# Fused local attention and gated MLP in fp32: each group of tokens in two phases, the down product with 128 rows and token tiles as stationary operand

## The edit

A group now has two phases. First come all 12 slots of up products, still as 9 pairs on two 64-row arrays, with three pairs of PSUM banks in place of two. All 12 high and 12 low feature blocks stay in SBUF. Then come four token tiles of the down product: for each tile and feature block a 128x128 block of the features is the stationary operand, and the matmuls move 384 columns of `[high | low]` weights for the high part and 192 columns of high weights for the low part. A tile has the tokens on the partitions, so no transposes of the output are left; ScalarE copies one half of the sums, VectorE adds the other, into the output tile. The attention steps are placed anew: 6 in the slots, 7 in the first two tiles. The attention is transposed with 128 rows after the third tile, its tail doubled on chip by VectorE in place of a DMA, and the transposed tiles have one buffer in place of two. The weights are loaded and split in three column blocks, `w_out` last.

```diff
-CONV_IN_SLOT = [2, 0, 1, 1, 1, 2, 2, 1, 2, 1, 0, 0]
-XT_SLOT = 10
-OT_SLOT = 4
-DOWN_IN_SLOT = [(-3, -2), (-1,), (), (0,), (1,), (2,), (3,), (4,), (5,), (6,), (7,), (8,)]
-RING = 4
+CONV_IN_SLOT = [0, 0, 0, 1, 1, 0, 1, 1, 0, 1, 1, 0]
+CONV_IN_TILE = [4, 3, 0, 0]
+XT_TILE = 2
+READY = 10
+BANKS = 3
+RING = 3
...
-        hid_hi = [sb(f"hid_hi{i}", [P, GCOLS], F32R) for i in range(RING)]
-        hid_lo = [sb(f"hid_lo{i}", [P, GCOLS], F32R) for i in range(RING)]
+        hid_hi = [sb(f"hid_hi{i}", [P, GCOLS], F32R) for i in range(MT)]
+        hid_lo = [sb(f"hid_lo{i}", [P, GCOLS], F32R) for i in range(MT)]
...
+        gate_ps = [ps[:, 2 * i * 512:(2 * i + 1) * 512] for i in range(BANKS)]
+        value_ps = [ps[:, (2 * i + 1) * 512:(2 * i + 2) * 512] for i in range(BANKS)]
+        down_ps = [ps[:, i * 512:i * 512 + 2 * D] for i in (6, 7)]
+        main_ps, tail_ps = gate_ps[BANKS - 1], value_ps[BANKS - 1]
...
+            def transposes(g):
+                pe.wait_ge(conv_steps, (g + 1) * NC)
+                for t in range(GT):
+                    last = nc.tensor.transpose(main_ps[:, t * P:(t + 1) * P], attn_main[:, t, :], ident[:])
                 last.then_inc(xt_ready, 1)
+                for t in range(GT):
+                    last = nc.tensor.transpose(tail_ps[:, t * P:(t + 1) * P], attn_tail[:, t, :], ident[:])
+                last.then_inc(xt_ready, 1)
...
-                elif j > 0 and not (first and j < 2):
-                    pe.wait_ge(hid_done, q - 1)
+                if j >= BANKS:
+                    pe.wait_ge(hid_done, q - BANKS + 1)
...
-            def down(n, j, first=False):
-                pe.wait_ge(hi_done, slot(n, j) + 1)
-                main_hi, main_lo, tail = (down_w[:, j, i * P:(i + 1) * P] for i in range(3))
-                for w, x, sums, opens in ((main_hi, hid_hi, down_main, True), (main_lo, hid_hi, down_main, False),
-                                          (tail, hid_hi, down_tail, True), (main_hi, hid_lo, down_main, False),
-                                          (tail, hid_lo, down_tail, False)):
-                    for h in range(2):
-                        rows = slice(h * HALF, (h + 1) * HALF)
-                        last = nc.tensor.matmul(sums[h], w[rows], x[j % RING][rows, :],
-                                                start=opens and j == 0, stop=x is hid_lo and j == MT - 1)
+            def down_tile(n, t, first):
+                dst = down_ps[t % 2]
+                rows = slice(t * P, (t + 1) * P)
+                if not (first and t < 2):
+                    pe.wait_ge(tile_added, GT * n + t - 1)
+                for blocks in (range(0, READY), range(READY, MT)):
+                    for j in blocks:
+                        if t == 0:
+                            pe.wait_ge(hi_done, slot(n, j) + 1)
+                        nc.tensor.matmul(dst, hid_hi[j][:, rows], down_w[:, j, :], start=j == 0, stop=False)
+                    for j in blocks:
+                        if t == 0:
+                            pe.wait_ge(lo_done, slot(n, j) + 1)
+                        last = nc.tensor.matmul(dst[:, 0:D], hid_lo[j][:, rows], down_w[:, j, 0:D],
+                                                start=False, stop=j == MT - 1)
+                last.then_inc(tile_done, 1)
...
+                for j in range(MT):
+                    up(n, j, first)
+                for t in range(GT):
+                    down_tile(n, t, first)
+                    if t == XT_TILE and not final:
+                        transposes(n + 1)
...
+            def copy_half(n, t, first):
+                act.wait_ge(tile_done, GT * n + t + 1)
+                nc.scalar.copy(out_half[t % 2][:], down_ps[t % 2][:, D:2 * D]).then_inc(half_copied, 1)
...
+            def add_out(n, t, par, stores):
+                dve.wait_ge(half_copied, GT * n + t + 1)
+                ins = nc.vector.tensor_tensor(out_sb[par][:, t * D:(t + 1) * D], down_ps[t % 2][:, 0:D],
+                                              out_half[t % 2][:], ALU.add)
+                ins.then_inc(tile_added, 1)
...
+                hid_low(n, MT - 1)
+                for t in range(GT):
+                    step = conv_steps_of(n, par, final, step, CONV_IN_TILE[t])
+                    add_out(n, t, par, half)
+                    if t == XT_TILE and not final:
+                        split_xt(n + 1)
```

More of the change, by code:

```diff
@@ L176, in weight_pieces @@
                     yield up_raw[c][:, cols], up_hi[c][:, cols], up_lo[c][:, cols]
[L177 to L198, removed]
+            yield down_raw[:], down_w[:, :, 0:D], down_w[:, :, D:2 * D]
         def softmax_tiles(g, count):
@@ L206, in softmax_tiles @@
             return w, st, spread
[L208 to L224, removed]
         @block.sync
@@ L375, in up @@
-            def up(n, j, par, first, final):
+                    last = nc.tensor.transpose(tail_ps[:, t * P:(t + 1) * P], attn_tail[:, t, :], ident[:])
+                last.then_inc(xt_ready, 1)
+            def up(n, j, first):
                 gate, value = slice(0, HALF), slice(HALF, P)
-                if j == 0:
-                    pe.wait_ge(xt_hi_done, 2 * n + 1)
-                    pe.wait_ge(xt_split, 2 * n + 2)
                 if first and j * P % WCOLS == 0:
-                    k = j * P // WCOLS
-                    pe.wait_ge(weights_lo, CHUNKS * (k + 1) + 2 * (k > 0))
-                q, b = slot(n, j), bank(j)
+                    pe.wait_ge(weights_lo, CHUNKS * (j * P // WCOLS + 1))
+                q, b = slot(n, j), j % BANKS
@@ L385, in up @@
                 cols = slice(j * P, (j + 1) * P)
-                if j in (OT_SLOT + 1, XT_SLOT + 1):
-                    pe.wait_ge(hid_done, q)
-                elif j > 0 and not (first and j < 2):
-                    pe.wait_ge(hid_done, q - 1)
-                if j == OT_SLOT + 2 and not first:
-                    pe.wait_ge(out_copied, n)
-                own, last, other = (0, 1), (2, 2), (1, 0)
-                for chunks in (own, other, last):
-                    if chunks == last and j == OT_SLOT and not first:
-                        pe.wait_ge(hid_done, q)
-                        pe.wait_ge(tail_added, n)
-                    if chunks == last and j == XT_SLOT and not final:
-                        pe.wait_ge(hid_done, q)
-                        pe.wait_ge(conv_steps, (n + 2) * NC)
+                if j >= BANKS:
+                    pe.wait_ge(hid_done, q - BANKS + 1)
@@ L402, in up @@
+                own, last, other = (0, 1), (2, 2), (1, 0)
+                for chunks, x in ((own, xt_main), (last, xt_tail), (other, xt_swap)):
                     for wt, part in ((up_hi, 0), (up_lo, 0), (up_hi, 1)):
-                        if j == 0 and chunks == other and wt is up_hi:
+                        if j == 0 and wt is up_hi and x is xt_swap:
                             pe.wait_ge(xt_swapped[part], 32 * (n + 1))
-                        if j == 0 and chunks == last and wt is up_hi and part == 0:
-                            pe.wait_ge(xt_doubled, 16 * (n + 1))
@@ L407, in up @@
-                        x = {own: xt_main, other: xt_swap, last: xt_tail}[chunks][par][:, part, :]
-                        opens = chunks == own and wt is up_hi and part == 0
-                        ends = chunks == last and part == 1
-                        g = nc.tensor.matmul(gate_ps[b], wt[chunks[0]][gate, cols], x[gate],
+                        elif j == 0 and wt is up_hi:
+                            ready = 2 * n + (1 if x is xt_main else 2)
+                            pe.wait_ge(xt_split if part else xt_hi_done, ready)
@@ L411, in up @@
+                        opens = x is xt_main and wt is up_hi and part == 0
+                        ends = x is xt_swap and part == 1
+                        g = nc.tensor.matmul(gate_ps[b], wt[chunks[0]][gate, cols], x[gate, part, :],
                                              start=opens, stop=ends)
-                        v = nc.tensor.matmul(value_ps[b], wt[chunks[1]][value, cols], x[value],
+                        v = nc.tensor.matmul(value_ps[b], wt[chunks[1]][value, cols], x[value, part, :],
@@ L435, in group @@
-            def group(n, par, first=False, final=False):
-                for j in range(MT):
-                    up(n, j, par, first, final)
-                    if j == OT_SLOT and not first:
-                        out_transposes(n - 1)
-                    if j == XT_SLOT and not final:
-                        transposes(n + 1, 1 - par)
-                    for k in DOWN_IN_SLOT[j]:
-                        if k >= 0:
-                            down(n, k, first)
-                        elif not first:
-                            down(n - 1, MT + k)
+            def down_tile(n, t, first):
+                dst = down_ps[t % 2]
+                rows = slice(t * P, (t + 1) * P)
+                if first and t == 0:
+                    pe.wait_ge(weights_lo, CHUNKS * WC + 1)
```

(107 more changed lines are left out.)

194 lines of the change are left out of this document (50 added, 144 removed).

## The computation

```python
w = softmax(weight_gen, axis=-1)                 # (4, 4096, 8 heads, 7 taps)
attn[b, s, h*24+g] = sum_k w[b, s, h, k] * x_pad[b, s + k, h*24+g]   # causal window of 7 tokens
x = attn.reshape(16384, 192)
gate = x @ w_gate                                # 192 x 1536
value = x @ w_val                                # 192 x 1536
out = (gate * sigmoid(gate) * value) @ w_out     # 1536 x 192
```

## Baseline

| | kernel before |
|---|---|
| time, median of 3 | 1414.55 us |
| time of the profiled execution | 1414.63 us |
| its span | 1412.9 us |
| PE (matmul) busy | 1305.5 us, 92% |
| PEld (weight load) busy | 1034.1 us, 73% |
| DVE (VectorE) busy | 1022.9 us, 72% |
| ACT (ScalarE) busy | 568.3 us, 40% |
| POOL (GpSimd) busy | 52.9 us, 4% |
| DMA, mean | 54 GB/s |
| granted TensorE clock, mean | 0.989 |

### One profiled run, no edit

The page is one execution under the profiler, slowest core; times in us unless marked ns, Lnnn a source line. Parts: engine busy times, 40 slices in busy tenths (PEclk is TensorE's granted clock), DMA queues, the critical chain, the costliest instruction groups (busy, mean ns, idle before and its releaser), DMA issues. The chain is left out here.

```text
span 1412.9 us, 29494 instructions
## 1 busy us (share of the span) xinstructions
PE 1305.5 (92%) x11520; PEld 1034.1 (73%) x11520; DVE 1022.9 (72%) x1468; ACT 568.3 (40%) x1082; POOL 52.9 (4%) x42
## 2 busy tenths in 40 slices
PE   0978889999999999999999999999999999999997
PEld 0766767777777777777777777777777777777776
DVE  8778876777767677777777777777777676777763
ACT  3244334343444334344434344434444443444433
POOL 7210100000000000000000000000000000000000
PEclk9999999999999999999999999999999999999999
DMA  9111011101111110111111112111011112101110
GB/s 267 44 51 51 23 51 61 61 25 47 61 61 50 61 56 16 61 61 59 52 61 30 43 61 61 50 61 61 14 58 61 61 50 61 37 36 61 33 23 23
DMA packets 25828, 76.68 MB, mean 54 GB/s; under 512 B 4048, under 2 KB 7120, under 8 KB 25680
## 3 DMA queue, kind: packets, MB, share of 16 engines
q1 hardware_dynamic: 25808, 76.43, 17.8%
HBM read 38.66 MB, written 12.58 MB: 36 GB/s over the span
## 5 line engine op out<-in xcount | busy, mean ns | idle before, releaser
L520 ACT ACTIVATE silu<-ps 128x512 f32<-128x512 f32 x384 | 230.1, 599 | 805.9 <-PE ps L410 803.2
L665 DVE TENSOR_TENSOR hid<-ps,silu 128x512 f32<-128x512 f32 x384 | 265.1, 690 | 357.6 <-PE ps L412 182.9
L410 PE MATMUL ps<-xt_tail,up_hi 64*128 64x512 f32 x768 | 310.1, 404 | 53.0 <-DVE attn_tail L603 27.7
L431 PE MATMUL ps<-hid_hi,down_w 64*128 64x512 f32 x2304 | 333.8, 395 | 0.0
L410 PE MATMUL ps<-xt_main,up_hi 64*128 64x512 f32 x768 | 306.1, 399 | 14.1 <-DVE hid L665 10.9
L412 PE MATMUL ps<-xt_tail,up_hi 64*128 64x512 f32 x768 | 310.1, 404 | 0.0
L412 PE MATMUL ps<-xt_main,up_hi 64*128 64x512 f32 x768 | 306.2, 399 | 0.0
L410 PE MATMUL ps<-xt_swap,up_hi 64*128 64x512 f32 x768 | 301.7, 393 | 0.1
L412 PE MATMUL ps<-xt_swap,up_hi 64*128 64x512 f32 x768 | 301.8, 393 | 0.0
L622 DVE TENSOR_TENSOR hid_lo<-hid,hid_hi 128x512 fp32r<-128x512 f32 x384 | 280.7, 731 | 0.1
L431 PEld LDWEIGHTS ps<-hid_hi,down_w 64*128 64x128 f32 x2304 | 214.6, 187 | 41.2
(11 more groups left out here) (63 smaller groups left out, 1819.0 us busy)
## 6 DMA issues: line engine op xcount, KB each, us to landing
slab<-in_x SPq DMA_DIRECT2D x30, 960.0 KB
xt_swap<-xt_main SPq DMA_DIRECT2D x128, 128.0 KB, 2.3
out<-out_sb SPq DMA_DIRECT2D x32, 384.0 KB, 2.3
xt_tail<-xt_tail SPq DMA_DIRECT2D x32, 256.0 KB, 3.0
probs<-in_weight_gen SPq DMA_DIRECT2D x1, 3136.0 KB, 12.1
slab<-in_x SPq DMA_DIRECT2D x2, 840.0 KB
up_raw<-in_moe_w_gate SPq DMA_DIRECT2D x12, 96.0 KB, 6.7
up_raw<-in_moe_w_val SPq DMA_DIRECT2D x12, 96.0 KB, 6.6
```

The costliest lines, as they stand in the source:

```text
L410: g = nc.tensor.matmul(gate_ps[b], wt[chunks[0]][gate, cols], x[gate], start=opens, stop=ends)
L431: last = nc.tensor.matmul(sums[h], w[rows], x[j % RING][rows, :], start=opens and j == 0, stop=x is hid_lo and j == MT - 1)
L520: nc.scalar.activation(silu[j % 2][:], gate_ps[bank(j)], ACT.Silu).then_inc(silu_done, 1)
L665: nc.vector.tensor_tensor(hid[j % RING][:], value_ps[bank(j)], silu[j % 2][:], ALU.mult).then_inc(hid_done, 1)
```

## A guess before measuring

TensorE was taken to bound the kernel: about 2.3 us of waits gone a group, 0.8 and 0.3 new, net about 1.0, 32 us over 32 groups, perhaps 3 more at the end, less some at the start: 1384 us, between 1350 and 1440.

## Timing with the edit

Faster: a run takes 4.4% less time than it did.

The changed kernel takes 1351.19 us (median of 4 runs, 1350.45 to 1351.39), the kernel before 1413.99 us on the same chip: a ratio of 0.9556, 95% interval 0.954 to 0.9573. It is 62.8 us faster; the forecast was about 30 us.

A forecast was written before the change was run, and what follows sets the result against it.

The forecast's parts named there:

- What bounds the kernel: Matmuls: TensorE bounds the kernel, its down pairs following without a gap at 0.226 us per pair of 512 columns.
- The down product is nearly even: Down phase: 13.6 us a group before, 48 x 0.28 = 13.4 us after.
- The short matmul is held by the weight load: Down product: 192 columns would take 0.085 us, but can't go faster than the next weight load, 0.11 us.
- The rival, a 192-column matmul as dear as a 512-column one: Down product: 0.226 us per short matmul, 19 us a group, about 1565 us in all; chance of slower 0.30.
- the new waits of about 1.1 us a group: Down phase and phase change: new waits of about 0.8 us for the first sum and 0.3 us for last features.
- VectorE's four attention steps ahead of the first tile's sum: First tile: steps of 0.97 us after two low parts of 0.73 us delay TensorE's bank, about 0.8 us.
- the last features at the phase change: Between up and down products: a new wait of about 0.3 us a group.
- The sum: Whole group: gains less new waits give net about 1.0 us a group, 32 us over 32 groups.
- The waits that go, 2.3 us a group by estimate: Group's edge: waits for the copied tail, a similar one in slot 10 and several short ones go, about 2.3 us.
- the one of 0.82 us: Group's edge: TensorE's wait for the copied tail, 0.82 us a group, goes.
- several short waits where two pairs of PSUM banks turn over: Old structure's PSUM turnover: short waits go, counted within the about 2.3 us a group, no size of their own.
- The ends: Start and end of the kernel: the shorter end gives perhaps 3 us more, the start takes some back.

The follow-up runs named there:

- the same cure for the start-up: Later groups' softmax spread over groups 0 to 7: 1333.61 us on the old structure of 1348.7 us, 1320.51 us on the changed kernel.

## Looking back

### Why the direction was right and the size half of what came

**The cause.** The kernel became 62.8 us faster (0.9556 of before, interval 0.954 to 0.9573) because TensorE no longer waits for the next group's inputs at the group's edge. Before, it waited in every group 0.51 us for the attention and 0.83 us for rows copied by DMA, and weight loads that came late stood around these waits and, three times a group, behind a pair of PSUM banks that was not free yet. A steady group went from 41.67 to 39.57 us, and 28 such groups are 58.9 us. Neither the phases nor the new form of the down product was needed for it: the old kernel with its input transposes one slot earlier and its attention steps done by slot 7 takes 1348.7 us, with a group of 39.72 us. With the attention steps alone moved it takes 1388.2 us. And the changed kernel with one thing put back, the DMA copy of the tail rows, takes 1409.5 us, or 1373.4 us if this copy is issued ahead of two others on its queue. What the phases do beside removing these two waits comes to a net of 0.15 us a group (39.72 to 39.57).

**What bounds the kernel: right.** TensorE's matmuls follow each other at 0.226 us a pair of 512 columns before and after; a slot of up products is 2.04 us in both.

**The down product is nearly even: right.** The forecast was 13.4 us against 13.6; measured are 13.9, 0.3 us more than before (0.18 us for 384 columns, 0.11 for 192, 48 times). The short matmul is held by the weight load, as forecast: with 128 columns in place of 192 the kernel took 1349.9 us against 1351.2, and with long and short ones in turn 1350.3. The Trainium skill, "TensorE: Matmul & The Clock Gate", section "LDWEIGHTS (loading the stationary operand)", says that a load's time goes by its columns, over 1.2 GHz, and not by its rows; for 128 columns that gives an estimate of 107 ns. The trace agrees: two loads of 64 rows start 0.11 us apart before, and 192-column matmuls with a new load of 128 rows for each start 0.109 us apart after.

**The rival, a 192-column matmul as dear as a 512-column one: did not happen.** 0.11 us, not 0.226.

**The step that failed: the new waits of about 1.1 us a group.** The prediction set 0.8 us for VectorE's four attention steps ahead of the first tile's sum and 0.3 us for the last features at the phase change. In steady groups TensorE waits for neither. At the phase change only 0.1 us is left: the first down matmul starts 0.32 us after the last pair of up products, where a pair costs 0.226. So the mechanism was right and its size was not.

The first sum ends 6.89 us after the down phase begins, and TensorE wants its bank at 6.98 us. The prediction had 6.8 us for the bank (two tiles of 3.4 us) and, with the wait of 0.8, 7.6 us for the sum, 0.7 us too late. Of these, 0.25 us come from the lengths: it took the rows' mean lengths, 0.97 us for a step and 0.73 us for a low part, as what one costs VectorE, 5.34 us in all. The trace has 5.09, since in a chain without waits the next instruction starts after 0.87 and 0.60 us. The other 0.45 us lie in where this chain starts: measured are 1.45 us after the down phase begins, and with 0.35 us for the sum itself the prediction's 7.6 leave 1.9. It gives no number for that start, so why it came out too late stays open. The margin of 0.09 us is thin: with a fifth step ahead of the sum the kernel took 1386.3 us, 1.08 us more a group.

**The sum.** The prediction's own terms, 2.3 us gone, 1.1 new and 0.2 from the down product, give 1.4 us a group and not the 1.0 it went on with. With the new waits at nothing and the down product 0.3 us dearer in place of 0.2 cheaper its terms give 2.0 us; measured are 2.10.

**The waits that go, 2.3 us a group by estimate: about right.** In the old structure 0.71 us go with the attention wait, which the prediction took to be as long as the one of 0.82 us (it was 0.51), and 1.24 us with the copied rows and what stands beside them, 1.95 in all. The prediction also counted several short waits where two pairs of PSUM banks turn over. They were there: three late weight loads a group, by the distances of the matmuls behind them about 0.2 us each, an estimate. The changed kernel, with its transposes behind the up products, has none, and not because of its third pair of banks: with two pairs its steady group is 39.57 us as with three, without a late load of this kind, and the time is 1357.2 us.

**The ends: under-rated.** The forecast was 3 us at the end, partly taken back at the start. Measured are 10.9 us gained at the end and 5.5 lost in the first groups, 3.4 us of each being down products that only changed places. That leaves 7.5 us for the shorter end and 2.1 for the start.

**What stays open.** The old structure with the same cure for the start-up got to 1333.6 us and the new one to 1320.5, though their steady groups differ by 0.15 us. Whether that is the phases (which put VectorE's, ScalarE's and GpSimd's idle time in one place) or only the choice of slots isn't settled.

### What to carry to other kernels

Take an in-order engine's cost from the distance between the starts of neighbouring instructions in a chain without waits, not from the row's mean length; where a budget is nearly even, that 10 to 18% decides whether there is a wait at all (here 0.25 us in the chain, with a margin of 0.09). Before a kernel is restructured to lose a wait, move its producer one place earlier and give the steps ahead of it the room they need, both at once: the transposes alone a slot earlier gave 5 us, since the wait only changed its name, the attention alone 24.5, both together 64. And look at what runs once: the softmax of the later groups, moved into idle time at the group's edges, gave 31 to 40 us, half to two thirds of what the restructuring gave.

### What the runs showed of the hardware that was not expected

- A small copy in SBUF costs its queue as well as its landing. One issue takes about 0.6 us of the queue (2.40 us for four; the tail copy's own row says 0.53), and putting the tail copy ahead of two others gave 36 us over the kernel.
- VectorE stands still beside GpSimd when both read two SBUF operands: a subtraction of 0.68 us took 3.13 us beside a GpSimd instruction of 2.96 us. An add with one operand in PSUM kept its 0.36 us beside it. The Trainium skill, "SBUF — State Buffer", section "SBUF: two separate sides", calls the shared port pair "an exclusive lock, not a bandwidth split", and names a VectorE instruction with two SBUF inputs against a GpSimd instruction that reads SBUF. The trace agrees in both cases.
- An exponential between silus costs 4.1 us of ScalarE, of which 2 x 1.28 us are table loads.
- TensorE's granted clock in the early groups has stretches at the lower of its two levels. In one of the changed kernel TensorE waited 1.71 and 1.57 us between 126 and 130 us, and the clock is 0.50 (1.2 GHz) from 130 to 140 us. Others lie between 30 and 185 us, and from 200 to 1340 us the clock is 1.00 (2.4 GHz). With the softmax spread these waits are gone and the mean is 1.0 over the whole kernel.
